# Delta-rule attention with two feed-forward layers: where in a slot the key lengths, the keys and the low part of the state are made

**Profiler page.** How to read it: one execution, slowest core, us unless ns; L and a number is a source line. 1 busy time by engine, 2 the same in 40 slices (tenths; PEclk the granted TensorE clock), 3 DMA queues, 4 the chain that set the end, 5 groups by cost and what they waited for, 6 DMA issues and landing times.

```text
span 1242.5 us, 36464 instructions
## 1 busy us (share of the span) xinstructions
PE 1167.4 (94%) x15975; PEld 1027.9 (83%) x15975; DVE 635.2 (51%) x1045; ACT 628.6 (51%) x1217; POOL 459.0 (37%) x316
## 2 busy tenths in 40 slices
PE   3667999999999999999999999999999999999998
PEld 1345899999999999999999999998888888888886
DVE  5787666666666666666666665353212121212111
ACT  4455666666666666666666666445232323232322
POOL 2656665555666666666666664000000000000000
PEclk9987999999999999999999999999999999999999
DMA  4221011111111111111111100052000101010000
GB/s 126 90 80 37 15 28 28 28 28 28 28 28 29 28 28 28 28 28 28 29 28 29 28 16 16 15 186 83 21 31 1 51 1 51 1 52 1 11 16 26
DMA packets 40332, 44.47 MB, mean 36 GB/s; under 512 B 6000, under 2 KB 34288, under 8 KB 39792
## 3 DMA queue, kind: packets, MB, share of 16 engines
q1 hardware_dynamic: 40176, 42.15, 11.3%
HBM read 32.70 MB, written 9.44 MB: 34 GB/s over the span
## 4 chain that ended last, share of the span: by engine, by line
PE 72%; POOL 13%; DVE 7%; ACT 4%; issue 4%; DMA 0%; SPq 0%; ACTq 0%; DVEq 0%; POOLq 0%
PE bank L1215 16%; PE bank L1253 16%; PE bank L1268 16%; PE bank L1228 7%; POOL Noff L627 6%; PE bank L1098 6%; POOL Tt L643 4%; DVE small L880 3%; POOL small L605 3%; PE bank L1129 2%; PE bank L1156 1%; ACT NA_hi L680 1%; PE bank L1115 1%; DVE bank L984 1%; PE bank L1131 1%
## 5 line engine op out<-in xcount | busy, mean ns | idle before, releaser
L627 POOL TENSOR_TENSOR Noff<-NA_hi,const 128x512 f16<-128x512 f16 (+1 forms) x144 | 267.6, 1873 | 300.4 <-ACT NA_hi L680 300.2
L1041 DVE TENSOR_TENSOR g_lo<-gg,g_hi 128x512 fp32r<-128x512 f32 x96 | 66.5, 693 | 281.2 <-ACT gg L837 281.1
L834 ACT ACTIVATE g_hi<-bank 128x512 fp32r<-128x512 f32 x96 | 57.4, 598 | 259.8 <-PE bank L1253 259.8
L1215 PE MATMUL bank<-xT_hi,wg_hi 128*128 128x128 f16 x864 | 161.0, 220 | 0.7 <-DVE xT_lo L972 0.7
L1215 PE MATMUL bank<-xT_lo,wg_hi 128*128 128x128 f16 x864 | 160.8, 220 | 0.0
L1215 PE MATMUL bank<-xT_hi,wg_lo 128*128 128x128 f16 x864 | 160.7, 220 | 0.0
L1228 PE MATMUL bank<-hid_hi,wo_hi 128*128 128x128 f16 x864 | 158.6, 220 | 1.2 <-DVE hid_lo L989 1.2
L1215 PE MATMUL bank<-xT_hi,wv_hi 128*128 128x128 f16 x864 | 157.5, 220 | 2.2 <-DVE hid_lo L989 2.2
L1228 PE MATMUL bank<-hid_lo,wo_hi 128*128 128x128 f16 x864 | 158.1, 219 | 0.0
L1228 PE MATMUL bank<-hid_hi,wo_lo 128*128 128x128 f16 x864 | 158.0, 219 | 0.0
L1215 PE MATMUL bank<-xT_lo,wv_hi 128*128 128x128 f16 x864 | 157.2, 220 | 0.0
(11 more groups left out here) (149 smaller groups left out, 3321.6 us busy)
## 6 DMA issues: line engine op xcount, KB each, us to landing
stage<-w_out SPq DMA_DIRECT2D x7, 768.0 KB, 4.6
k_raw<-k_tok SPq DMA_DIRECT2D x24, 192.0 KB, 2.4
q_raw<-q_col SPq DMA_DIRECT2D x48, 96.0 KB, 2.6
v_raw<-v_tok SPq DMA_DIRECT2D x24, 192.0 KB, 2.8
x_col<-x2T SPq DMA_DIRECT2D x24, 192.0 KB, 2.1
xt_lo<-x_col SPq DMA_DIRECT2D x6, 768.0 KB, 4.9
out_col<-ot SPq DMA_DIRECT2D x6, 768.0 KB, 3.5
stage<-w_in SPq DMA_DIRECT2D x3, 1024.0 KB, 5.0
```

Of the source, the lines that this page charges most:

```text
L627: nc.gpsimd.tensor_tensor(Noff[:, u.par, level % 2, hs, :], NA_hi[:, u.tri, hs, 0, :], mask, ALU.mult).then_inc(s_pm, 1)
L834: nc.scalar.activation(g_hi[:, x.f % 4, :], HB[x.f % 4][:, :], ACT.Mish).then_inc(s_ghi, 1)
L1041: nc.vector.tensor_tensor(g_lo[:, x.f % 4, :], gg[:, x.f % 2, :], g_hi[:, x.f % 4, :].bitcast(F32), ALU.subtract).then_inc(s_glo, 1)
L1215: mm = nc.tensor.matmul(out[:, m * P:(m + 1) * P], w[:, k, f * P:(f + 1) * P], x[:, u.par, k, :], start=(k == 0 and i == 0), stop=(k == KT ...
```

**Starting point.**

| what | before |
|---|---|
| time, median of 3 | 1241.99 us |
| the profiled execution's own time | 1244.32 us |
| its span | 1242.5 us |
| TensorE (PE) busy | 1167.4 us, 94% |
| VectorE (DVE) busy | 635.2 us, 51% |
| ScalarE (ACT) busy | 628.6 us, 51% |
| GpSimd (POOL) busy | 459.0 us, 37% |
| from 200 to 700 us: PE busy | 483.46 of 500 us, granted clock 1.00 |
| key-length add (L880), VectorE, x24 | 179 / 2086 / 2094 ns (least, median, most) |

**Reference program.**

```python
def _attn_ref(q, k, v, beta):          # 4 batches, 8 heads, 768 tokens, 48 dims
    k_n = k / (np.linalg.norm(k, axis=-1, keepdims=True) + 1e-06)
    ...
    for t in range(S):
        y[:, :, t] = np.einsum('bhd,bhde->bhe', q[:, :, t], state)
        v_old = np.einsum('bhde,bhd->bhe', state, kt)
        state = state + bt[:, :, :, None] * np.einsum('bhd,bhe->bhde', kt, vt - v_old)

def _moe_ref(x, w_gate, w_val, w_out, rms_g):      # 3072 x 384, hidden 1536
    rms = np.sqrt(np.mean(x * x, axis=-1, keepdims=True) + 1e-06)
    xn = x / rms * rms_g
    g = xn @ w_gate
    silu = g * (1.0 / (1.0 + np.exp(-g)))
    return silu * (xn @ w_val) @ w_out

def _moe2_ref(x, w_in, w_out):                     # hidden 2048
    h = x @ w_in
    sp = np.where(h > 20.0, h, np.log1p(np.exp(np.minimum(h, 20.0))))
    return (h * np.tanh(sp)) @ w_out
```

**Patch.** The stream `prep` is parted in three. The sum of squares and the first power stand at 0.08 to 0.24 of the slot (at 0.2 and 0.4 before), the reciprocal and the keys at 0.39 to 0.47 (0.6 and 0.8 before), and the queries' two parts in a stream of their own at 0.5 to 0.94. The high and low part of the state leave the step `xT` and go to the steps `pow` and `xn` of `norm`. No instruction is added or taken away. In VectorE's list the key-length add (L880) and the reciprocal now come right behind the step `P1a` (the first eviction into Tm), then the low part of the hidden block, then the keys (L889), and then `P1b` (the second eviction into Tm); before, they stood behind `T6` and `P3`. In GpSimd's list the first power moves from behind the Tt sum (step `GA3`) to a place between the mask products of `GA1` and `GA3`, and the low part of the state moves ahead of the fifth mask.

```diff
--- before.py
+++ after.py
@@ -104,6 +104,7 @@
 INV_SECOND = INV[INV.index("P4"):]
 
 PREP = ["sum", "eps", "inv", "kn"]
+QUERY = ["q_hi", "q_lo"]
 CHAIN = ["KS", "U1", "NU", "TR", "KU", "Y"]
 NORM = ["ms", "pow", "xn"]
 
@@ -137,7 +138,8 @@
 
 
 STREAMS = {"x2": (-1, ["X2"], 0.45, 0.51), "mlp": (0, None, 0.0, 1.0), "chain": (1, CHAIN, 0.0, 0.5),
-           "norm": (1, NORM, 0.44, 0.8), "xT": (1, ["xT"], 0.78, 0.88), "inv": (2, None, 0.0, 1.0), "prep": (4, PREP, 0.1, 0.9)}
+           "norm": (1, NORM, 0.44, 0.8), "xT": (1, ["xT"], 0.78, 0.88), "inv": (2, None, 0.0, 1.0), "prep": (4, PREP[:2], 0.08, 0.24),
+           "keys": (4, PREP[2:], 0.39, 0.47), "query": (4, QUERY, 0.5, 0.94)}
 AHEAD = 4
 KEEP_WARM = 1
 DVE_LEAD = 0.03
@@ -603,7 +605,9 @@
                 if step == "eps":
                     pool.wait_ge(s_prep, prep_n(u, "sum"))
                     nc.gpsimd.tensor_tensor(small[:, 1, :], small[:, 0, :], powers[:, 0, :], ALU.pow).then_inc(s_len, 1)
-                elif step == "kn":
+
+            def query(step, u):
+                if step == "q_lo":
                     pool.wait_ge(s_qhi, u.count(1, 1))
                     nc.gpsimd.tensor_tensor(kq_lo[:, u.tri, :, 1, :], q_raw[:, u.par, :, :], kq_hi[:, u.tri, :, 1, :], ALU.subtract).then_inc(s_qlo, 1)
 
@@ -648,10 +652,9 @@
                 if step == "ms":
                     pool.wait_ge(s_norm, norm_n(u, "ms"))
                     nc.gpsimd.tensor_tensor(small_m[:, 2:3], small_m[:, 1:2], powers[:, 1, 0:1], ALU.pow).then_inc(s_rms, 1)
-
-            def xT(step, u):
-                pool.wait_ge(s_Shi, u.count(1, 1))
-                nc.gpsimd.tensor_tensor(S_lo[:, :, :], St[:, :, :], S_hi[:, :, :], ALU.subtract).then_inc(s_Slo, 1)
+                elif step == "xn":
+                    pool.wait_ge(s_Shi, u.count(1, 1))
+                    nc.gpsimd.tensor_tensor(S_lo[:, :, :], St[:, :, :], S_hi[:, :, :], ALU.subtract).then_inc(s_Slo, 1)
 
             def nothing(step, u):
                 pass
@@ -659,7 +662,7 @@
             pool.wait_ge(s_ready, 1)
             pool.wait_ge(s_const, 48)
             pool.wait_ge(s_causal, 1)
-            phase1_slots({"prep": prep, "inv": inv, "chain": nothing, "norm": norm, "xT": xT, "mlp": nothing, "x2": nothing,
+            phase1_slots({"prep": prep, "inv": inv, "chain": nothing, "norm": norm, "xT": nothing, "query": query, "keys": prep, "mlp": nothing, "x2": nothing,
                           "weights": nothing, "weights2": nothing}, POOL_LEAD, lambda: None)
 
 
@@ -734,7 +737,9 @@
                     if u.back(1).exists():
                         act.wait_ge(s_prep, prep_n(u.back(1), "sum"))
                     nc.scalar.activation(k_sq[:, :, :], k_raw[:, u.par, :, :], ACT.Square).then_inc(s_psq, 1)
-                elif step == "inv":
+
+            def query(step, u):
+                if step == "q_hi":
                     loaded(act, s_q, u, q_loads)
                     if u.back(3).exists():
                         act.wait_ge(s_cmm, cmm(u.back(3), "Y"))
@@ -749,16 +754,17 @@
                         act.wait_ge(s_xTm, u.count(1, 0))
                         act.wait_ge(s_norm, norm_n(u.back(1), "ms"))
                     nc.scalar.activation(xn[:, :], psC[:, 0:DM], ACT.Square, accum_out=small_m[:, 0:1]).then_inc(s_ysq, 1)
+                elif step == "pow":
+                    act.wait_ge(s_cd, cd(u, "S"))
+                    if u.back(1).exists():
+                        act.wait_ge(s_Slo, u.count(1, 0))
+                    nc.scalar.copy(S_hi[:, :, :], St[:, :, :]).then_inc(s_Shi, 1)
                 elif step == "xn":
                     act.wait_ge(s_rms, u.count(1, 1))
                     act.wait_ge(s_ysq, u.count(1, 1))
                     nc.scalar.activation(xn[:, :], psC[:, 0:DM], ACT.Copy, scale=small_m[:, 2:3]).then_inc(s_xn, 1)
 
             def xT(step, u):
-                act.wait_ge(s_cd, cd(u, "S"))
-                if u.back(1).exists():
-                    act.wait_ge(s_Slo, u.count(1, 0))
-                nc.scalar.copy(S_hi[:, :, :], St[:, :, :]).then_inc(s_Shi, 1)
                 act.wait_ge(s_xTm, u.count(1, 1))
                 if u.back(2).exists():
                     act.wait_ge(s_mmm, mmm(u.back(2), "V2"))
...
```

More of the change, by code:

```diff
@@ L823, in _ @@
             act.wait_ge(s_causal, 1)
-            phase1_slots({"prep": prep, "inv": inv, "chain": chain, "norm": norm, "xT": xT, "mlp": mlp, "x2": x2_out,
+            phase1_slots({"prep": prep, "keys": prep, "query": query, "inv": inv, "chain": chain, "norm": norm, "xT": xT, "mlp": mlp, "x2": x2_out,
                                "weights": weights, "weights2": weights2}, ACT_LEAD, first_x)
@@ L865, in _, with query @@
         def _(dve):
+            def query(step, u):
+                pass
             def prep(step, u):
@@ L1071, in prep @@
                 pass
+            query = prep
             def norm(step, u):
```

**Estimate beforehand.** TensorE sets the pace, at 31.37 us a slot. A new 2.5 us wait less 0.5 saved is 2.0 us a slot, 44 us over 22 slots, taken as 42 for the first slots: 1284 us, range 1241 to 1296.

**Effect.** The kernel now needs 2.8% more time.

| what | before | after |
|---|---|---|
| time, median | 1241.7 us (4 runs, 1239.62 to 1244.19) | 1277.41 us (4 runs, 1273.53 to 1280.45) |
| ratio to the kernel before | | 1.0285, 95% interval 1.025 to 1.0321 |
| the profiled execution's own time and span | 1244.32 us, 1242.5 us | 1273.53 us, 1271.7 us |
| TensorE busy, 200 to 700 us | 483.46 us, clock 1.00 | 468.24 us, clock 0.97 |
| mean granted clock over the span | 0.988 | 0.975 |

The instructions are the same, and the whole difference lies in the first phase: the last layer's first weight split on VectorE starts at 818.42 us before and at 847.59 us after, 29.2 us later, which is the difference of the spans. The medians differ by more, 35.7 us: the profiled execution of the kernel before was the slowest of its four runs, that of the changed kernel the fastest.

A forecast was written before the change was run, and what follows sets the result against it.

The forecast's parts named there:

- the path forecast: VectorE's add and key product, held beside GpSimd, delay the second Tm eviction; TensorE's level-2 product waits 2.5 us.
- The hold: On VectorE between the Tm evictions: add held to 413.78, key product till 415.87; TensorE waits 2.5 us a slot.
- The way that the forecast named against itself: VectorE's add wins a GpSimd gap, key product not held: 11 us stay saved, 1231 us; chance of faster 0.15.
- The gain: Earlier first power on GpSimd ends TensorE's 0.5 us wait for ScalarE's scaled rows: 11 us over about 22 slots.
- The first slots: Start of the run: bound otherwise, so 42 us was taken instead of 44 over 22 slots.

**Why the prediction was right, and where its sum was not.**

The time lay in the range (1284 us forecast, 1277.41 measured), and the path forecast is the one that the traces show. That the sum came out so near is luck: a gain that was taken too small and a cost that was missing nearly cancel.

**The main cause, shown.** The change puts VectorE's key-length add and key product between the two evictions into Tm (the copies of the first doubling level, which TensorE's second level reads), where GpSimd runs two mask products and the Tt sum back to back. VectorE is held in both: the add takes 2.11 us instead of 0.16 to 0.28, the key product 1.76 us instead of 0.56 to 0.66. In the kernel before they were held as well (medians 2.09 and 1.18 us), but at a place behind both of these evictions. Now the second eviction starts at 421.02 us of the trace, behind the held key product, and TensorE, which sets the pace, waits 1.85 us for it in every steady slot. With the two instructions in the same place, but the add on one column of eight and the key product as a reduction, which leaves the scaling of the keys out, they took 0.14 and 0.54 us beside the same GpSimd products, and the kernel took 1202.76 us. With only the add, the reciprocal and the key product put back to their old place it took 1208.53 us. Against 1277.41 us their place costs 69 us, and all else in the change gives 33 us against the 1241.43 us of the kernel before, measured beside it.

What holds VectorE is read from the times: the add ends at 418.63 us and the mask that ran beside it at 418.60, the key product at 421.10 and the Tt sum at 420.68. The Trainium skill, SBUF — State Buffer, "Who interferes with whom", says that VectorE and GpSimd share one pair of SBUF ports, and that a VectorE instruction with two SBUF inputs contends with a GpSimd instruction that reads SBUF. It also says that a VectorE instruction in a two-port mode contends with GpSimd, and that the one that issues first keeps the pair for its whole instruction while the other is blocked. A `tensor_reduce`, it says, never contends on this chip. The traces agree: beside the times above, the reduction put in for the key product took at most 553 ns. Whether the add, which has one SBUF input, ran in a two-port mode no run here shows.

**The hold and its size: right.** The forecast took both holds from one pair of rows (an add of 2.09 us under a mask of 2.13 us) and laid them into the new place: a wait of 2.5 us at TensorE. Measured were 1.9 us a slot for the eviction and 0.3 us for the low part of the hidden block, which stands behind the same held add. By TensorE's weight loads it is 2.0 and 0.43 us, together 2.4 us a slot. The way that the forecast named against itself, that the add slips into a gap between two GpSimd products, did not come: the median of the 24 adds is 2.109 us.

**The gain: mis-sized, 0.5 instead of 1.4 us a slot.** The forecast counted TensorE's wait for ScalarE's scaled rows as the only one that would go. But the other wait of 0.5 us, before the product of the keys with the state, went as well. The trace had named ScalarE's kq_hi as what released it; that kq_hi belongs to a later unit than the product's. By the code the product waits for the low part of the state, which GpSimd makes, and for the low part of the scaled rows, which had ended at 423.93 us. The rows of the kernel before:

```profile
426.54 0.91 POOL L654 TENSOR_TENSOR S_lo<-St,S_hi 128x384 f16<-128x384 f32 x1
...
427.74 0.20 PE L1156 MATMUL bank<-S_hi,kq_hi 128*128 128x96 f16 x1 [0.55 <-ACT kq_hi L696]
```

and of the changed kernel:

```profile
426.53 0.92 POOL L657 TENSOR_TENSOR S_lo<-St,S_hi 128x384 f16<-128x384 f32 x1
...
433.57 0.21 PE L1167 MATMUL bank<-S_hi,kq_hi 128*128 128x96 f16 x1
```

Before, the state's low part ended at 427.45 us, 0.29 us ahead of the product; in the changed kernel it ends 6.12 us ahead. That it ended the wait is read from these rows and not tried by itself. Without the held keys a slot takes 29.93 us against 31.33 before, 1.4 us less. That is about the two waits as the weight loads show them in the kernel before, 1.35 us a slot:

```profile
PEld bank L1193 <- ACT xn L755: 11.0, 16, 0.7
PEld bank L1156 <- ACT kq_hi L696: 10.6, 16, 0.7
```

Whether the earlier power or the state part's own move ended either wait was not tried apart.

**The clock: missing.** The forecast priced the wait at its own length. But in 11 of the last 18 slots the granted clock fell from 2.4 to 1.2 GHz behind the wait, and such a slot takes 33.98 us instead of 32.38. With TensorE's wait filled by products whose result is thrown away, every steady slot took 32.30 us and the kernel 1258.98 us: some 18 us of the loss are the clock's.

**The first slots: of the wrong sign.** The forecast counted 22 slots at 2.0 us, less 2 us for the first ones. Steady are the last 18, which leaves 6 us of the forecast for what comes before them; it took 7.3 us less than before (the first mask of the eighteenth slot from the end starts at 177.99 instead of 185.33 us). With the add, the reciprocal and the key product at their old place that mask starts at 172.27 us, so it is the other moves that shorten the start; by which of them was not taken apart.

So the profiled execution's sum is, in 18 slots: 2.45 us more for the waits (a short slot's 32.38 less 29.93; 44 us), 1.40 us less for the two waits that went (25 us), and 1.6 us in 11 of them for the clock (17.5 us, as one slot was a little shorter); with the start's 7.3 us less, that is 29 us, the difference of the spans. The forecast had 42 us. From there the gain takes off 16 us, the start 13 and the hold 1, and the clock adds 17.5.

**What to carry to other kernels.**

Before moving an elementwise instruction of VectorE with two SBUF operands, or a scalar form of several columns from SBUF to SBUF, look at what GpSimd runs at the new place: here the price was the rest of the GpSimd instruction (2.11 us), not the 0.28 us of the add, and all that stood behind it in VectorE's list paid too. When the pacing engine gets a new wait, price the clock behind it as well, from the granted clock in the trace. And when the profile names an engine that had long been done, or work of another unit, as the releaser of a wait on several semaphores, go through the others by hand, for a wait read wrong is a gain not counted.

**What the runs showed of the hardware that was not expected.**

- In the changed kernel the granted clock of TensorE halved for some 3 us behind a wait of 1.85 us, but not always: 11 of 18 slots with the same wait lost 1.6 us, 7 lost nothing. Products with no use, put into the wait, kept the clock up.
- A key-length add of one column (128x1) took 0.14 us beside GpSimd's mask, where that of eight columns (128x8) took 2.11 us.
- GpSimd was slower beside VectorE, too: with the keys at their old place, its low part of the state, which started at 428.65 us while VectorE's key product (428.45 and 0.66) was at work, took 1.23 us, against 0.91 in the kernel before. That VectorE held it is read from these times and was not tried by itself.
